# A v tile of the first batch in each of the last two units that run alone, and x loaded a unit sooner

### What does this kernel compute?

```python
def _attn_ref(r, k, v, w, u):            # batch 4, heads 8, seq 768, head_dim 48
    for t in range(S):
        cur = einsum('bhd,bhe->bhde', u * k[t], v[t])
        y[t] = einsum('bhd,bhde->bhe', r[t], state + cur)
        state = w * state + einsum('bhd,bhe->bhde', k[t], v[t])

def _moe_ref(x, w_in, w_spatial, b_spatial, w_out):   # x: y as (4, 768, 384), d_ff 1024
    h = maximum(x @ w_in, 0)
    u, v = h[..., :512], h[..., 512:]
    v_n = (v - mean(v)) / sqrt(var(v) + 1e-6)
    v_s = einsum('ts,bsd->btd', w_spatial, v_n) + b_spatial
    return (u * v_s) @ w_out

def _moe2_ref(x, w_in, conv_w, w_out):
    h = maximum(x @ w_in, 0)
    return (h * sigmoid(conv over 3 tokens of h)) @ w_out
```

### What was edited?

The last two of the six units that run alone (`AHEAD = 2`) are written out after the loop over the first four. Each of them has v tile 0 or 1 of the first batch between the coarse levels and the windows, as two products of 256 columns, in columns 192 to 447 of banks 4 and 5, beside the update. ScalarE applies the relu to it between the eviction of the next unit's base and that of y. `batch(0)` leaves out these two tiles. The first half of x is loaded in the iteration of unit 3 instead of unit 4; it is split in unit 4, on ScalarE after the first fade and on VectorE after `carry_on`.

```diff
@@ sync
             sp.wait_ge(pair_done, START + n + 1)
             load_kr(n + 2, k)
+            if n == NC // 2:
+                load_x(0, 0)
             sp.wait_ge(y_done, START + n + 1)
             load_kv(n + 2, k)
             store_y(n, k)
-            if n == NC - 2:
-                load_x(0, 0)
@@ vector
             carry_on(n, k, n, ALONE)
+            if n == NC - AHEAD:
+                low_x(0, 0)
             for g in PLACED[3:]:
                 place(n, k, g, ALONE)
...
         fade(NC, NC % 2, 0, start_ready, faded_early)
-        low_x(0, 0)
@@ scalar
+        def relu_ahead(i):
+
+            act.wait_ge(v_prod, i + 1)
+            act.activation(v[:, i, :].rearrange("p (a n) -> p a n", a=2), psum[:, 4:6, HP * D:HP * D + FU // 2],
+                           ACT.Relu).then_inc(v_relu, 1)
...
             fade(n, k, 0, start_ready, faded_early)
+            if n == NC - AHEAD:
+                split_x(0, 0)
             high_w1(n)
             fade(n, k, 1, middle_ready, faded_late)
             base(n + 1, 1 - k)
+            if n >= NC - AHEAD:
+                relu_ahead(n - NC + AHEAD)
             evict_y(n, n // 2, k)
...
             own(b, 0)
-            relu_v(b, 0)
-            relu_v(b, 1)
+            if b:
+                relu_v(b, 0)
+                relu_v(b, 1)
...
-        split_x(0, 0)
         act.wait_ge(fn_loaded, START)
@@ tensor
-        def update(n, k, home):
+        def update(n, k, home, before=0):
...
+            if before:
+                pe.wait_ge(v_relu, before)
...
-        def unit(n, k):
+        def unit(n, k, ahead=None):
...
-            update(n, k, ALONE)
+            update(n, k, ALONE, ahead or 0)
             pairs(n, k, ALONE)
             from_state(n, k)
             coarse(n + 1)
+            if ahead is not None:
+                pe.wait_ge(start_ready, n + 2)
+                v_ahead(ahead)
             pe.wait_ge(carried, START + n + 1)
...
+        def v_ahead(i):
+
+            pe.wait_ge(xT_low, KX)
+            pe.wait_ge(w1_low, 2)
+            for half in range(2):
+                cols = slice(FU + half * FU // 2, FU + (half + 1) * FU // 2)
+                last = product(pe, psum[:, ALONE["update"] + half, HP * D:HP * D + FU // 2],
+                               lambda a, k: xT[:, a, k, i * 128:(i + 1) * 128],
+                               lambda c, k: w_in(c)[:, k, cols], range(KX), True, True)
+            last.then_inc(v_prod, 1)
...
             first(b, 0)
-            v_tile(b, 0)
-            v_tile(b, 1)
+            if b:
+                v_tile(b, 0)
+                v_tile(b, 1)
...
-        with pe.Fori(0, NC // 2) as p:
+        with pe.Fori(0, (NC - AHEAD) // 2) as p:
             for k in range(2):
                 unit(p * 2 + k, k)
-        pe.wait_ge(w1_low, 2)
+        for i in range(AHEAD):
+            unit(NC - AHEAD + i, i % 2, i)
```

More of the change, by code:

```diff
@@ L29 @@
 NJ = 2 * QU
+AHEAD = 2
 VS = 4
@@ L453, in _, with low_x @@
         dve.wait_ge(table_moved, 1)
+        def low_x(b, h):
+            for j in range(KX):
+                dve.wait_ge(xT_high, 2 * KX * b + KX * h + j + 1)
+                span = slice(h * HS, (h + 1) * HS)
+                dve.tensor_tensor(xT[:, 1, j, span], x_in[:, j, span], xT[:, 0, j, span].bitcast(fp32),
+                                  ALU.subtract).then_inc(xT_low, 1)
         for n in range(NC):
@@ L465, in _ @@
             scale_r(n + 1, *following)
[L467 to L473, removed]
         def mv_of(g, c):
@@ L835, in evict_y @@
             copy(y[:, k, :, :].rearrange("p h (x t) -> p x h t", x=2), src).then_inc(y_ready, 1)
[L837 to L844, removed]
         def split_x(b, h):
@@ L852, in split_x @@
                 copy(xT[:, 0, j, h * HS:(h + 1) * HS], x_in[:, j, h * HS:(h + 1) * HS]).then_inc(xT_high, 1)
+        def relu_ahead(i):
+            act.wait_ge(v_prod, i + 1)
+            act.activation(v[:, i, :].rearrange("p (a n) -> p a n", a=2), psum[:, 4:6, HP * D:HP * D + FU // 2],
+                           ACT.Relu).then_inc(v_relu, 1)
+        base(0, 0)
+        for n in range(NC):
+            k = n % 2
+            fade(n, k, 0, start_ready, faded_early)
+            if n == NC - AHEAD:
+                split_x(0, 0)
+            high_w1(n)
+            fade(n, k, 1, middle_ready, faded_late)
+            base(n + 1, 1 - k)
+            if n >= NC - AHEAD:
+                relu_ahead(n - NC + AHEAD)
+            evict_y(n, n // 2, k)
         def relu_v(b, i):
@@ L1135, in first @@
             if not final(b):
-                update(n, k, home_of(b, i))
+                update(n, k, home_of(b, i), AHEAD if begun(b, i) else 0)
             if not begun(b, i):
```

### What did one profiled run look like?

The page is one execution under the profiler, slowest core; times in us unless marked ns, Lnnn a source line. Parts: engine busy times, 40 slices in busy tenths (PEclk is TensorE's granted clock), DMA queues, the critical chain, the costliest instruction groups (busy, mean ns, idle before and its releaser), DMA issues. The chain is left out here.

```text
span 661.5 us, 22007 instructions
## 1 busy us (share of the span) xinstructions
PE 629.9 (95%) x9456; PEld 591.4 (89%) x9456; DVE 438.7 (66%) x782; ACT 284.5 (43%) x619; POOL 238.9 (36%) x198
## 2 busy tenths in 40 slices
PE   4978889999999999999999999998999999999998
PEld 4878778999888999888899989898999999999997
DVE  5667697566778566768647643223977787787774
ACT  4255354113154121346112245345756646656665
POOL 3456333121334222325212114463445344343433
PEclk9577699999999999999899999999999999999999
DMA  7467421235220525221423210604105105100101
GB/s 250 140 171 214 135 67 43 64 98 166 92 70 25 167 67 176 80 92 41 139 68 106 85 49 14 249 1 103 41 1 146 69 1 144 73 0 1 73 1 71
DMA packets 34999, 59.44 MB, mean 90 GB/s; under 512 B 2912, under 2 KB 27616, under 8 KB 34912
## 3 DMA queue, kind: packets, MB, share of 16 engines
q1 hardware_dynamic: 30208, 51.11, 24.5%
q0 software_dynamic: 4704, 7.08, 4.3%
HBM read 41.66 MB, written 16.52 MB: 88 GB/s over the span
## 5 line engine op out<-in xcount | busy, mean ns | idle before, releaser
L1550 POOL TENSOR_TENSOR gated<-work,gated 128x383 fp32r<-128x383 f32 x64 | 77.2, 1226 | 117.8 <-ACT gated L1469 117.8
L65 PE MATMUL psum<-w,vn 128*128 128x384 f32 x576 | 110.7, 341 | 0.9 <-POOL vn L723 0.9
L65 PE MATMUL acc<-w,gated 128*128 128x384 f32 x576 | 106.1, 338 | 0.4 <-POOL gated L1550 0.4
L65 PEld LDWEIGHTS psum<-w,vn 128*128 128x128 f32 x576 | 98.5, 188 | 3.9 <-POOL vn L723 2.2
L65 PEld LDWEIGHTS acc<-w,gated 128*128 128x128 f32 x576 | 101.3, 188 | 0.8 <-POOL gated L1550 0.8
L416 DVE COPY_PREDICATED blocks<-mask,psum 128x256 f32<-128x256 int32 x96 | 49.2, 513 | 64.9 <-issue 29.2
L1027 PE MATMUL psum<-lev 48*64 48x32 f32 x3840 | 77.4, 230 | 12.1 <-DVE lev L364 5.3
L1027 PEld LDWEIGHTS psum<-lev 48*64 48x64 f32 x3840 | 70.4, 146 | 20.0 <-issue 18.9
L788 ACT ACTIVATE gated<-work 128x384 fp32r<-128x384 f32 x32 | 16.8, 524 | 143.9 <-DVE work L525 142.0
L364 DVE TENSOR_TENSOR lev<-kr,powers 112x512 f32<-112x512 f32 x90 | 61.2, 719 | 6.4 <-PE psum L1027 5.7
L703 POOL TENSOR_TENSOR kr<-kr,wu 112x512 f32<-112x512 f32 x24 | 26.2, 1091 | 108.3 <-DVE r_state L391 54.6
(11 more groups left out here) (86 smaller groups left out, 982.0 us busy)
## 6 DMA issues: line engine op xcount, KB each, us to landing
kr<-in_kr SPq DMA_DIRECT2D x24, 448.0 KB, 4.2
kv<-in_kv SPq DMA_DIRECT2D x24, 416.0 KB, 3.6
w_raw<-in_w SPq DMA_DIRECT2D x10, 768.0 KB, 6.9
first_out<-x2s SPq DMA_DIRECT2D x18, 384.0 KB, 3.8
attention_out<-y SPq DMA_DIRECT2D x48, 96.0 KB, 2.1
x_in<-attention_out SPq DMA_DIRECT2D x8, 576.0 KB, 4.3
x_other<-first_out POOLq DMA_DIRECT2D x4, 1152.0 KB, 7.6
out_dram<-out SPq DMA_DIRECT2D x24, 192.0 KB, 2.0
```

Source lines behind the costliest of these rows:

```text
L65: last = pe.matmul(out, left(a, k), right(c, k), start=(first and k == ks[0] and n == 0), stop=(final and k == ks[-1] and n == 2))
L1550: pool.tensor_tensor(gated[:, g % 2, 1, lo:hi], work[:, g % 2, lo:hi], gated[:, g % 2, 0, lo:hi].bitcast(fp32), ALU.subtract).then_inc(g_l ...
```

### How fast was the old version?

| | |
|---|---|
| median time, 3 runs | 668.37 us (666.05 to 669.29) |
| time of the profiled execution | 663.32 us |
| span of the profiled execution | 661.5 us |
| mean granted clock of TensorE | 0.966 of full |
| TensorE matmul busy | 629.9 us, 95% |
| TensorE weight load busy | 591.4 us, 89% |
| VectorE busy | 438.7 us, 66% |
| ScalarE busy | 284.5 us, 43% |
| GpSimd busy | 238.9 us, 36% |

### What happened to the run time?

The kernel now needs 1.1% more time.

The changed kernel took 674.25 us (median of 4 runs, 673.46 to 674.94), the kernel before 667.21 us (4 runs, 664.75 to 669.29): ratio 1.0107, 95% interval 1.0058 to 1.0155. Repeated later beside the kernel before it took 674.28 us against 669.24 (12 and 23 runs): 1.0073, 1.0039 to 1.0107. It is slower, by about 5 to 7 us, and above the forecast range.

What follows compares the result with a forecast made beforehand. A loop across engines bounds the units that run alone, then v tile 3 waits for x's second half. Its shift of -0.6 to +1.4 us, with slightly less waiting for statistics, gave 668.7 us, no real change, range 664.5 to 672.5.

Steps and rivals of the forecast that it cites:

- The loop of y, eviction, fade, update, next coarse levels: Units that run alone: this loop across engines, not TensorE alone, sets the end; TensorE waited 1.37 us for it.
- The next coarse levels at 70.2 us: After the last units' tiles: each tile pushes y_done back, so the next coarse levels come at 70.2 instead of 66.94 us.
- A tile takes 2.6 us: TensorE, each moved v tile: eighteen multiplications of 256 columns take 2.6 us, twice nearly 5.2.
- The split delays VectorE by 1.5 us, inside a wait: VectorE, earlier split of x: 1.5 us of delay, inside the wait before the next coarse levels.
- The last y evicted at 77.3 to 79.3 us: End of the units that run alone: last y evicted about 77.3 us, at half clock about 79.3, against 72.17 before.
- v tile 3 hangs on the second half of x: First batch: load follows the last y's store, 4.4 us to issue, about 5.5 to landing and splitting; start 87.1 to 89.1.
- The 1.82 us of waiting for x go away: TensorE after the units that run alone: the change takes away its 1.82 us wait for x before the v tiles.
- A little less waiting for statistics behind v tile 3: Behind v tile 3: slightly less waiting for statistics, no size given.
- The sum for v tile 3: Start of v tile 3: 87.1 to 89.1 against 87.69 us, a sum of -0.6 to +1.4 us.

### Why was the prediction wrong?

The forecast was 668.7 us, range 664.5 to 672.5; the kernel took 674.25 and 674.28 us. The main cause, the only part of the change shown to make a loss of this size by itself, is that the last two units, written out behind the loop, bring TensorE instructions that it hasn't got yet, and it stands until they come. Written out with nothing else changed, they made the kernel 1.0101 times as long (1.0061 to 1.0141; 675.53 us), the whole loss. The second cause is the two tiles in their new place: with both put back into the first batch and the rest of the change kept, the kernel took 670.64 us, 3.6 less, and cut to one pass in place they gave back 2.4 us.

How the loss divides between the two isn't settled, since the parts overlap. Taking x sooner by itself, with the loop kept and the tiles in the batch, cost nothing (668.47 us against 668.74), and with x sooner, writing the units out cost 2.2 us (668.47 to 670.64) and not 6.4. In the changed trace the stop for instructions ended at 66.14 us and the low part of x, which tile 0 needs, was ready at 65.68, so either alone would have held tile 0 nearly as long. With VectorE's subtraction for x cut from 3.58 to 1.59 us and the stop kept, the ratio was still 1.0071, that of the change in its repetition (1.0073).

Step by step:

- The loop of y, eviction, fade, update, next coarse levels sets the end of each unit, so the tiles push it. Right: in the changed trace VectorE's update in unit 5 waited 4.92 us for the fade, and the next coarse levels began 2.9 us after that update, at 77.69 us.
- The next coarse levels at 70.2 us. Wrong by 7.5 us, and this is the step that failed. The prediction looked at the order of the work and at the tiles, and put at nothing that a loop's body becomes new code. TensorE stood for 4.33 us after 113 of 128 coarse multiplications, with the reason "issue"; the trace of before had a stop of 3.52 us of the same sort in unit 0, when the loop's body was new. The tile at the lower clock, 1.6 us more than reckoned, is in the 7.5 us too.

The fence shows the stop in the changed kernel; the next one is the same place in the kernel with the loop kept, x taken sooner and the tiles in the batch, where all 128 run through.

```profile
66.14 0.65 PE L1039 MATMUL psum<-lev 48*64 48x32 f32 x15 [4.33 <-issue]
```

```profile
60.22 3.64 PE L1036 MATMUL psum<-lev 48*64 48x32 f32 x128 [0.34 <-DVE lev L365]
```

- A tile takes 2.6 us. It took 4.21 us, both times, at the lower clock, 1.2 GHz. Nine multiplications of 512 columns, as many columns in all, took 2.35 us in the same trace where the granted clock was 1.00 and 4.21 us where it was 0.50, so the clock is the whole difference; the estimate took its price at the upper level, and the half clock was added only for the last eviction. That the stop caused the lower clock isn't shown. Before tile 0 the granted clock fell from 1.00 to 0.52 in the window from 62 to 64 us, in which TensorE did nothing; before tile 1 it fell from 1.00 in 76 to 78 us to 0.50 in 80 to 82 with TensorE at work; and in the change repeated it was 0.50 from 18 to 74 us, long before the stop, and tile 0 took 4.21 us as well.
- The split delays VectorE by 1.5 us, inside a wait. It was 3.58 us: the first of the three subtractions took 2.64 us instead of 0.55, until 0.4 us after GpSimd's subtraction for the weights had ended (60.90 to 64.32 us). Where GpSimd did nothing beside them, three took 1.59 us. In the kernel with the loop kept and only x taken sooner this delay made the windows of unit 4 wait 3.16 us, so it wasn't inside a wait.
- The last y evicted at 77.3 to 79.3 us. It was 86.77: against 77.3 that is 9.5 us, of which 7.5 stand in the coarse levels and 1.6 in the second tile.
- v tile 3 hangs on the second half of x, 9.9 us behind that eviction. Right in kind, 11.5 us in fact: 5.2 from the eviction to the issue of the load (86.77 to 91.96), 6.3 for landing and splitting (to 98.23).
- The 1.82 us of waiting for x go away. Right, but by itself worth nothing: with x taken sooner and nothing else changed, 668.47 us against 668.74.
- A little less waiting for statistics behind v tile 3. It didn't show in the sum: from that tile's start to the end it was 573.8 us before and 574.3 after, with the tile's first nine multiplications 1.9 us longer (4.21 at the lower clock, 2.33 before).

The sum for v tile 3 was -0.6 to +1.4 us; measured it started 10.5 us later, in two traces whose spans are 11.0 apart. What the sum lacked are the stop, the tiles' price at the lower clock and the longer subtraction.

The Trainium skill, on the page Runtime: NRT & Kernel Launch, section Instruction fetch mechanics, says that instructions come in blocks of 16 KiB, each of 256 instructions, over the sequencer's own DMA queue, and that crossing from one to the next is mostly hidden. The blocks agree with this case: 252 multiplications and weight loads lay between each two stops of TensorE when the units were written out alone. "Mostly hidden" doesn't hold here: the stop in unit 4 was 0.98 to 4.33 us long in the seven traces that have the last two units written out behind the loop. The same section says that a kernel is better off written out than with branches; here all six units written out were the slowest, 679.02 us, ratio 1.0168 (1.0102 to 1.0234), and the measurement decides.

How long a stop is goes by what else is on the queues. With the units written out and a weight piece of 768 KB loaded later, the same stop was 0.98 us instead of 2.63, at the same clock; with the piece in its old place six traces had 2.62 to 4.33 us. Not settled is how much of the time then still lost (673.73 us) is the lower clock, which held throughout those units, and how much the later stops. The tiles ahead with the loop kept weren't tried, and neither was the change with a short stop and a short way of x together.

### What carries over to other kernels?

A loop over short instructions can be worth something by itself: here its body of two units had stops for instructions in the first pass only. Writing passes out to put something into two of them has a price, and a hint of it stands where the body ran for the first time, in the "issue" stops on TensorE while the queues are busy. And work moved from behind a chain into it must be measured against the chain: here a wait for x of 1.82 us was to be won, and two tiles of 4.21 us each went into the chain for it.

### What did the runs show of the hardware?

- The stop for instructions in unit 4 came after the same 113 coarse multiplications in all seven traces with the last two units written out behind the loop, and with nothing else changed the stops were 252 multiplications and weight loads apart, in code of small multiplications (48x32 to 64x64 elements). Stops of 0.2 to 4.3 us were seen; the one in unit 4 was 0.98 us where a data load of 768 KB had been moved away and 2.62 to 4.33 where it hadn't (DMA share 0.92 in the window before the stop of 4.33 us). In the changed kernel one instruction packet (q8, 16 KB by the page's 1.16 MB in 71) moved in the window 62 to 64 us, as the data ran out; the view doesn't say for which engine:

```profile
q1 hardware_dynamic: 119, 0.42, 68.3%
q8 instruction: 1, 0.02, 3.4%
```

- VectorE's subtraction with both operands in SBUF, begun beside one of GpSimd, ended 0.4 us behind it (2.64 us long instead of 0.55). The kernel before has it as well: a fade of 0.36 us took 1.07 when it began beside GpSimd's 3.46 us instruction. The next two fences are VectorE and GpSimd of the kernel before.

```profile
69.48 1.07 DVE L426 TENSOR_TENSOR faded<-state,wfade 112x192 f32<-112x192 f32 x1
...
75.01 0.36 DVE L426 TENSOR_TENSOR faded<-state,wfade 112x192 f32<-112x192 f32 x1
```

```profile
66.88 3.46 POOL L710 TENSOR_TENSOR w<-w_raw,w 128x1536 fp32r<-128x1536 f32 x1
```

- The Trainium skill, SBUF — State Buffer, section SBUF: two separate sides, says that such a VectorE operation and a GpSimd one lock each other out for a whole instruction; the trace agrees, with the waiting one ending 0.2 to 0.4 us behind the other.
- The kernel before differs from run to run with the granted clock: 661.41 to 673.34 us for mean clocks of 0.969 to 0.942, over 71 runs, correlation -0.85, or 0.33 us for each 0.001. A profile at 0.966, as here, shows a kernel some 5 us faster than its median; two profiles are comparable in the order of their waits, not in their spans.
